# Second layer in seven block products instead of eight, in three passes of 768 tokens, with the split weight sums kept in DRAM

## What was changed

The gate/value product of one chunk is written as a 2 x 2 block product. The weights' blocks are A11, A12 (gate, lower and upper half of the 512 inputs) and A21, A22 (value); the tokens' blocks are B11, B12, B21, B22 (halves of the inputs by halves of a pass of 768 tokens). Seven products of sums replace the eight (Winograd's form of Strassen's scheme), each of 6 matmuls of 384 columns. There are three passes of 768 tokens. One block of work k (36 in all) has 7 products into two banks in turn, seven sums on VectorE, a copy on ScalarE, and the sigmoid, multiplies and splits for two halves of tokens; 18 matmuls of 512 columns for output rows of block k-1 are put between the products. The weight sums are formed on GpSimd and split by ScalarE and VectorE, one block ahead, during the first pass. Each split set is stored in DRAM, and passes two and three load it, into two buffers in turn. The token sums and their splits are made for a whole pass at a time, around the change from one pass to the next. Not shown in the diff: the token differences (GpSimd) and their splits, the output layer's weights (split apart from the rest, partly in the first pass), the first weight set, split during the first layer's last part, and the placing of all of this in SBUF.

```diff
-T2 = 384
+T2, HT = 768, 384
...
+PRODUCTS = ("A11.B11", "S2.T2", "A12.B21", "S3.T3", "S1.T1", "S4.B22", "A22.T4")
+NP = len(PRODUCTS)
+W_BLOCK = (0, 5, 1, 2, 4, 6, 3)
...
+        y_from = (b11, t2, b21, t3, t1, b22, t4)
...
+        w_both = [wbuf[:, at:at + 2 * NP * BLK] for at in (tail, one_at)]
+        w_split = [[both[:, part * NP * BLK:(part + 1) * NP * BLK] for part in range(2)] for both in w_both]
+        w_d = nc.dram_tensor("w_scratch", (C2, P, 2 * NP * BLK), F32, kind="Internal").ap()
...
+        m_banks = [ps_h[:, 0:HT], ps_pt[:, 0:HT]]
...
+            def store_w(k):
+                eng.wait_ge(v_w2lo, k + 1)
+                eng.dma_start(w_d[k, :, :], w_both[k % 2].bitcast(F32)).then_inc(d_w_out[k % 2], 16)
+            def load_w(k):
+                eng.wait_ge(e_m, products_done(k - 2))
+                eng.wait_ge(d_w_out[k % 2], 8 * C2)
+                eng.dma_start(w_both[k % 2].bitcast(F32), w_d[k % C2, :, :]).then_inc(d_w_in[k % 2], 16)
...
+            load_y(1)
+            for k in range(1, C2 - 1):
+                store_w(k)
+                if k + 2 < C2:
+                    load_w2(k + 2)
+            for k in range(C2, NK):
+                v, c = divmod(k, C2)
+                load_w(k)
+                if k == C2:
+                    store_w(C2 - 1)
+                if c in (2, 3):
+                    store_out(v - 1, c - 2)
+                if c == 4 and v + 1 < V2:
+                    load_y(v + 1)
...
+            def weight_sums(k):
+                a11, a12, a21, a22, s1, s2, s4 = (w_from[k % 2][:, i * BLK:(i + 1) * BLK] for i in range(NP))
+                eng.wait_ge(d_w2[k % 2], 16 * (k // 2) + 16)
+                eng.tensor_tensor(s1, a21, a22, ALU.add).then_inc(p_s, 1)
+                eng.wait_ge(p_s, 4 * k + 1)
+                eng.tensor_tensor(s2, s1, a11, ALU.subtract).then_inc(p_s, 1)
+                eng.tensor_tensor(a21, a11, a21, ALU.subtract).then_inc(p_s, 1)
+                eng.wait_ge(p_s, 4 * k + 2)
+                eng.tensor_tensor(s4, a12, s2, ALU.subtract).then_inc(p_s, 1)
...
+            weight_sums(2)
+            for k in range(NK):
+                v, c = divmod(k, C2)
+                a_low(k, 1)
+                a_low(k, 0)
+                if k + 3 < C2:
+                    weight_sums(k + 3)
+                if c in T_CHUNKS and v + 1 < V2:
+                    y_difference(v + 1, T_CHUNKS[c])
...
+            def w2_high(k):
+                eng.wait_ge(p_s, 4 * k + 4)
+                if k == 0:
                     eng.wait_ge(e_o, NH)
+                elif k == 1:
+                    eng.wait_ge(e_y, w1_gone(one_at + 2 * NP * BLK))
                 else:
-                    eng.wait_ge(e_y, (PARTS - 1) * C1 + min(C1, -(-(c + 1) * W2C // W1C)) + CR)
-                src = w2_stage[i % W2_STAGES].rearrange("p (w n) -> p w n", w=3)
-                eng.activation(w2_at(c)[0], src, ACT.Copy).then_inc(a_w2hi, 1)
+                    eng.wait_ge(e_m, products_done(k - 2))
+                    eng.wait_ge(d_w_out[k % 2], 16 * (k // 2))
+                eng.activation(w_split[k % 2][0], w_from[k % 2], ACT.Copy).then_inc(a_w2hi, 1)
...
+            y_out(PARTS - 1, [0, 1])
+            for k in range(NK):
+                v, c = divmod(k, C2)
+                splits = c == C2 - 1 and v + 1 < V2
+                first_copied(k)
+                if k > 0:
+                    a_high(k - 1, 1)
+                    a_high(k - 1, 0)
+                else:
+                    y_out(PARTS - 1, [2, 3])
+                if splits:
+                    y_high(v + 1, 0)
+                sigmoid(k, 0)
+                if k < C2 - 1:
+                    w2_high(k + 1)
+                if splits:
+                    for i in range(1, 4):
+                        y_high(v + 1, i)
+                if v > 0 and c == 0:
+                    store_rows(v - 1, range(4))
+                sigmoid(k, 1)
+                if splits:
+                    for i in range(4, NP):
+                        y_high(v + 1, i)
+                if v > 0 and c == 0:
+                    store_rows(v - 1, range(4, OT))
+            a_high(NK - 1, 1)
+            a_high(NK - 1, 0)
+            store_rows(V2 - 1, range(OT))
...
+            def w2_low(k, part):
+                n = (NP + 1) // 2 * BLK
+                cols = slice(n, NP * BLK) if part else slice(0, n)
+                hi, lo = w_split[k % 2]
+                eng.wait_ge(a_w2hi, k + 1)
+                low = eng.tensor_tensor(lo[:, cols], w_from[k % 2][:, cols], hi[:, cols].bitcast(F32), ALU.subtract)
+                if part:
+                    low.then_inc(v_w2lo, 1)
...
+            def sum_u2(k):
+                eng.wait_ge(e_m, products_done(k, 1))
+                eng.wait_ge(a_m1, k + 1)
+                eng.tensor_tensor(u2_b, m_bank(k, 1), m1_b, ALU.add).then_inc(v_u2, 1)
+            def sum_c11(k):
+                eng.wait_ge(e_m, products_done(k, 2))
+                eng.tensor_tensor(c11_b, m_bank(k, 2), m1_b, ALU.add).then_inc(v_c11, 1)
+            def sum_u3(k):
+                eng.wait_ge(e_m, products_done(k, 3))
+                eng.wait_ge(v_u2, k + 1)
+                eng.tensor_tensor(u3_b, m_bank(k, 3), u2_b, ALU.add).then_inc(v_u3, 1)
+            def sums_u4_c22(k):
+                eng.wait_ge(e_m, products_done(k, 4))
+                eng.tensor_tensor(u4_b, m_bank(k, 4), u2_b, ALU.add).then_inc(v_u4, 1)
+                eng.wait_ge(v_u3, k + 1)
+                eng.tensor_tensor(c22_b, m_bank(k, 4), u3_b, ALU.add).then_inc(v_c22, 1)
+            def sum_c12(k):
+                eng.wait_ge(e_m, products_done(k, 5))
+                eng.wait_ge(v_u4, k + 1)
+                eng.tensor_tensor(c12_b, m_bank(k, 5), u4_b, ALU.add).then_inc(v_c12, 1)
+            def sum_c21(k):
+                eng.wait_ge(e_m, products_done(k, 6))
+                eng.tensor_tensor(c21_b, m_bank(k, 6), u3_b, ALU.add).then_inc(v_c21, 1)
+            def silu(k, half):
+                eng.wait_ge(a_sig[half], k + 1)
+                eng.tensor_tensor(t_b[half], c12_b if half else c11_b, sig_b[half], ALU.mult).then_inc(v_t[half], 1)
+            def gated_value(k, half):
+                eng.wait_ge(v_t[half], k + 1)
+                eng.wait_ge(v_c22 if half else v_c21, k + 1)
+                wait(eng, p_alo[half], k)
+                eng.tensor_tensor(a_b[half], c22_b if half else c21_b, t_b[half], ALU.mult).then_inc(v_a[half], 1)
+            for i in range(2, NP):
+                y_low(0, i)
+            for k in range(NK):
+                v, c = divmod(k, C2)
+                splits = c == C2 - 1 and v + 1 < V2
+                follows = c == 0 and v > 0
+                if follows:
+                    y_low(v, 3)
+                sum_u2(k)
+                if follows:
+                    y_low(v, 4)
+                sum_c11(k)
+                if splits:
+                    y_low(v + 1, 0)
+                silu(k, 0)
+                if follows:
+                    y_low(v, 5)
+                sum_u3(k)
+                if follows:
+                    y_low(v, 6)
+                if splits:
+                    y_low(v + 1, 1)
+                if k < C2 - 1:
+                    w2_low(k + 1, 0)
+                sums_u4_c22(k)
+                if k < C2 - 1:
+                    w2_low(k + 1, 1)
+                if 1 <= k <= C2 - 9:
+                    wo_low(8 + k)
+                if splits:
+                    y_low(v + 1, 2)
+                sum_c12(k)
+                sum_c21(k)
+                silu(k, 1)
+                gated_value(k, 1)
+                gated_value(k, 0)
...
+            def product(k, i):
+                if i == 0:
+                    if k < C2:
+                        eng.wait_ge(v_w2lo, k + 1)
+                    else:
+                        eng.wait_ge(d_w_in[k % 2], 16 * ((k - C2) // 2) + 16)
+                    wait(eng, v_c12, k)
+                elif i == 1:
+                    wait(eng, v_c21, k)
+                else:
+                    eng.wait_ge((a_m1, v_u2, v_c11, v_u3, v_c22)[i - 2], k + 1)
+                v, c = divmod(k, C2)
                 if c == 0:
+                    eng.wait_ge(v_ylo, v * NP + i + 1)
+                w_hi, w_lo = w_split[k % 2]
+                y_hi, y_lo = y_split[i]
+                for d in range(KC // 2):
+                    cols = slice(W_BLOCK[i] * BLK + d * P, W_BLOCK[i] * BLK + (d + 1) * P)
+                    for n, (w, y) in enumerate(((w_hi, y_hi), (w_hi, y_lo), (w_lo, y_hi))):
+                        mm = eng.matmul(m_bank(k, i), w[:, cols], y[:, d, :], start=d == 0 and n == 0,
+                                        stop=d == KC // 2 - 1 and n == 2)
+                mm.then_inc(e_m, 1)
+            def out_pieces(k):
+                v, c = divmod(k, C2)
+                w_hi, w_lo = wo_split[c]
+                def piece(j, n):
+                    t = O_ORDER[j]
```

(220 more changed lines are left out.)

152 lines of the change are left out of this document (49 added, 103 removed).

## The program it belongs to

```python
# 4 sequences x 576 tokens = 2304 tokens, 8 heads of 64
attn = softmax(q @ k.T / 8 + bias) @ v            # bias: small MLP of relative positions, per head
x = attn laid out as (2304, 512)
h = x @ w_in                                      # 512 -> 2048
x = (h - tanh(h)) @ w_out                         # 2048 -> 512
g = x @ w_gate                                    # 512 -> 1536   (second layer)
val = x @ w_val                                   # 512 -> 1536
out = (g * sigmoid(g) * val) @ w_out2             # 1536 -> 512
```

## The kernel as it stood

| | before |
|---|---|
| median of three runs | 1205.53 us |
| the profiled execution: its span in the trace | 1203.5 us |
| PE (TensorE matmul) busy | 1178.2 us, 98% |
| PEld (weight load) busy | 1082.2 us, 90% |
| DVE / ACT / POOL busy | 603.8 / 565.3 / 535.7 us |
| DMA moved | 125.46 MB, mean 104 GB/s |
| chain that ended last | PE 90%, DVE 5%, ACT 2%, issue 1%, POOL 1% |

### Profiler output for the unedited kernel

One profiled execution on the slowest core, in us unless ns is written; L12 is line 12 of the kernel. 1 busy time (PEld: TensorE's weight loads), 2 busy tenths in 40 slices (PEclk: granted clock), 3 DMA queues, 4 the chain that ended last, 5 costly groups with the idle time before them and its releaser, 6 DMA issues.

```text
span 1203.5 us, 20247 instructions
## 1 busy us (share of the span) xinstructions
PE 1178.2 (98%) x7354; PEld 1082.2 (90%) x7354; DVE 603.8 (50%) x1371; ACT 565.3 (47%) x1164; POOL 535.7 (45%) x585
## 2 busy tenths in 40 slices
PE   7789999999999999999999999999999999999998
PEld 4366899999999999999999999999999999999998
DVE  8977888756666666666666444311212112121111
ACT  8987676655565555556555545312212122121211
POOL 2266777665666558777877422111111111111111
PEclk9999999999999999999999999999999999999999
DMA  7798664443444335444544433100000000000000
GB/s 229 219 266 252 217 190 142 139 120 110 122 132 127 103 86 172 139 135 125 169 135 134 142 132 119 39 27 27 27 1 27 27 27 27 1 27 1 27 1 27
DMA packets 77763, 125.46 MB, mean 104 GB/s; under 512 B 17120, under 2 KB 40672, under 8 KB 77664
## 3 DMA queue, kind: packets, MB, share of 16 engines
q1 hardware_dynamic: 77664, 124.16, 34.7%
HBM read 104.07 MB, written 20.05 MB: 103 GB/s over the span
## 4 chain that ended last, share of the span: by engine, by line
PE 90%; DVE 5%; ACT 2%; issue 1%; POOL 1%; DMA 0%; POOLq 0%; DVEq 0%; ACTq 0%
PE ps_y L1571 16%; PE ps_h L1552 15%; PE ps_s L1687 13%; PE ps_y L1698 12%; PE ps_h L1687 6%; PE ps_pt L1687 6%; PE ps_s L1466 6%; PE ps_pt L1523 6%; PE ps_pt L1485 5%; DVE feat L1148 1%; PE ps_pt L1552 1%; DVE feat_third L1148 1%; PE ps_y L1451 1%; PE ps_pt L1495 1%; PE ps_y L1507 1%
## 5 line engine op out<-in xcount | busy, mean ns | idle before, releaser
L791 POOL TENSOR_TENSOR fr<-tanh_b,fr 128x384 fp32r<-128x384 f32 x72 | 73.0, 1014 | 378.1 <-ACT fr L1081 378.1
L1571 PE MATMUL ps_y<-fr,wbuf 128*128 128x384 f32 x1152 | 230.0, 337 | 0.0
L1552 PE MATMUL ps_h<-fr,wbuf 128*128 128x384 f32 x1056 | 206.6, 339 | 0.8 <-DVE g_b L1217 0.4
L1571 PEld LDWEIGHTS ps_y<-fr,wbuf 128*128 128x128 f32 x1152 | 198.2, 188 | 0.8 <-POOL fr L726 0.7
L1552 PEld LDWEIGHTS ps_h<-fr,wbuf 128*128 128x128 f32 x1056 | 181.6, 188 | 2.2 <-DVE g_b L1217 0.9
L852 ACT ACTIVATE prob<-prob,negmax 128x576 f32<-128x576 f32 (+1 forms) x160 | 124.0, 775 | 122.4 <-DVE negmax L1184 121.9
L721 POOL TENSOR_SCALAR prob<-prob,rowinv 128x576 f32<-128x576 f32 (+1 forms) x160 | 134.2, 840 | 86.2 <-DVE rowinv L1195 86.0
L726 POOL TENSOR_TENSOR fr<-g_b,fr 128x384 fp32r<-128x384 f32 x96 | 100.3, 1045 | 138.6 <-ACT fr L883 138.6
L1698 PE MATMUL ps_y<-wbuf,fr 128*128 128x512 f32 x648 | 161.1, 393 | 0.0
L1698 PEld LDWEIGHTS ps_y<-wbuf,fr 128*128 128x128 f32 x648 | 120.5, 188 | 22.1
L1200 DVE TENSOR_TENSOR wbuf<-ps_pt,wbuf 128x512 fp32r<-128x512 f32 (+1 forms) x136 | 91.5, 673 | 51.2 <-ACT wbuf L866 46.8
(11 more groups left out here) (139 smaller groups left out, 1948.4 us busy)
## 6 DMA issues: line engine op xcount, KB each, us to landing
biasb<-bias_scratch SPq DMA_DIRECT2D x64, 288.0 KB, 3.1
raw<-k_t SPq DMA_DIRECT2D x59, 288.0 KB, 3.0
biasb<-bias_scratch SPq DMA_DIRECT2D x64, 216.0 KB, 2.8
bias_scratch<-w_raw SPq DMA_DIRECT2D x72, 144.0 KB, 2.9
biasb<-bias_scratch SPq DMA_DIRECT2D x64, 144.0 KB, 3.0
w_raw<-w_chunks SPq DMA_DIRECT2D x16, 512.0 KB, 5.3
prob<-w_chunks SPq DMA_DIRECT2D x8, 768.0 KB, 4.2
raw<-v_p SPq DMA_DIRECT2D x36, 160.0 KB, 2.3
```

The lines of the kernel that those rows point to most:

```text
L1552: mm = eng.matmul(hidden_bank(u, c)[:, 0:TOK], w[:, cols], x[:, d, :], start=d == 0 and i == 0, stop=d == KC - 1 and i == 2)
L1571: mm = eng.matmul(ps_y[:, d, 0:TOK], w[:, cols], g[c % 2], start=c == 0 and i == 0, stop=c == C1 - 1 and i == 2)
```

## A guess before measuring

The prediction took TensorE, without gaps in the second layer, as the bound: 1205.5 us, less 37 us of matmuls, plus 12 us of losses, gives 1180.5 us. It predicted 1180 us, range 1171 to 1196.

## Timing with the edit

The edit saved 2.8% of the run time.

The kernel after takes 1172.09 us, the median of four runs (1171.26 to 1172.66); the kernel before took 1205.67 us over the four runs that stand beside them. The ratio is 0.9722, with a 95% interval of 0.9708 to 0.9736: 33.6 us, or 2.8%, faster. The span of the profiled execution is 1170.0 us, against 1203.5 us.

A forecast was written before the change was run, and what follows sets the result against it.

The forecast's parts named there:

- 1.03 us for six matmuls: Each of 36 blocks in the second layer loses six 384-column matmuls at 0.171 us each, 37 us in all.
- all added work would hide under a block of 11.4 us: Second layer: the added VectorE, ScalarE and GpSimd work and weight loads fit under each block's remaining 11.4 us of TensorE matmuls.
- The added work itself: Per block: VectorE 6.1 us, plus about 2.1 us in the first pass; ScalarE 1.7 us; GpSimd 2 and some 3 us.
- The path to a slower kernel that the prediction named: Two banks: each of 252 products waits 0.16 us for its bank-freeing sum, 40 us, giving 1209 us; chance of slower 0.06.
- 12 us of losses: Second layer: estimated losses at the entry, block 0, first-pass bank hand-over, changes of pass and end, 12 us together.
- The entry into the second layer: Start of the second layer: five token splits left on VectorE, 1 us each, with sums waiting behind them; 4 us lost.
- block 0: First block of the second layer: no output matmuls to cover its sums; 3 us lost.
- The tight handover of the two result banks: First pass of the second layer: tight hand-over of two banks between products; 2 us lost.
- The two changes of pass: Between the three passes of the second layer: 2 us lost for the two changes.
- The end: End of the second layer: 1 us lost.

## Afterwards

### Why the prediction was right, and which of its terms were too large

The main cause of the measured 33.6 us is that each of the 36 blocks (one group of 128 hidden columns for a pass of 768 tokens) has six 384-column matmuls fewer, while TensorE had no gaps before and has next to none after. Taking just as many matmuls out of the kernel before, and adding nothing, brought 36.6 us (1168.46 against 1205.04 us).

The prediction took 1.03 us for six matmuls, from 117 matmuls in 20 us, and 37 us in all. Their distance in the timeline of the kernel after is 1.04 us. This step held.

It said that all added work would hide under a block of 11.4 us. It does, and by starts a block takes 11.5 us: the first pass, with weight sums and splits, runs 315 matmuls in 60 us and so does the second, where the weights are reloaded instead, and no wait of TensorE is listed from 765 to 1155 us. The added work itself was sized too small: 8.2 us of VectorE and some 5 us of GpSimd to a block of the first pass, where 9.0 and 6.8 us are measured (47.22 and 35.25 us busy in 60 us, the output layer's weight splits included), still under the block. That an engine's busy time is below the block's length was not reason enough, though. With the same instructions, but the output matmuls all behind the seven products, the kernel took 1220.84 us, 48.8 us more: a first-pass block went from 11.5 to 14.0 us, as its seventh product waited for two sums behind a 1.6 us split. The places of the output matmuls give the sums their time. The path to a slower kernel that the prediction named, the handover of two banks at each product, is thus real; here it is covered.

The prediction allowed 12 us of losses, and 3.8 us came, which is why the time fell near the low end of its range (predicted 1180, measured 1172.09). Term by term:

- The entry into the second layer and block 0, its first block, were taken as 4 and 3 us, one after the other. They are one stretch and cost 3.3 us: ten products took 13.7 us instead of 10.4. The late token splits on VectorE mostly run while the first three products, which wait for none of VectorE's sums, are still going. With the weight split of the next block all but left out there, the ten products took 12.3 us.
- The tight handover of the two result banks in the first pass was put at 2 us and costs nothing measurable.
- The two changes of pass were put at 2 us; no wait is listed there. That this holds only because VectorE has room at that point is shown by the kernel that splits the weights again in every pass. It ran its blocks inside the passes at almost full pace, 11.5 to 11.6 us, but lost 12.3 us in all, nearly all of it at the changes of pass, where seven token splits came on top.
- The end was put at 1 us and cost about 0.5 us.

The step that failed is the one that added up each possible wait at its full size: 12 us where 3.8 us came. The order of work in a block had been weighed by how much each engine does, not by when each result is needed.

So the store and reload in DRAM are worth 11 to 12 us, but not by making the blocks cheaper: a reload lands in 7.3 us of the 11.5 us available, and redoing the splits is almost as invisible inside a pass. It keeps VectorE free at the two changes of pass.

### What to carry to other kernels

When the bottleneck engine has no gap, work taken from it is worth its full issue distance (here 0.173 us per matmul of 384 columns, from starts, not the modelled 0.336 us); check first that what replaces it is not only short enough but also in time, since a short urgent operation can stand behind a long one on its engine, as VectorE's sums of 0.55 us did behind a split of 1.6 us. With few result banks, put independent matmuls between the dependent ones: here their place alone was worth 48.8 us. Where work can be done in advance or again, count the load at the busiest place, such as a change of pass, and not the mean.

### What the runs showed of the hardware

A stall of TensorE can cost more than its length. In the kernel that splits the weights in every pass, TensorE was 83% busy from 880 to 890 us and 75% from 890 to 900 us, and the last of its waits there, 2.24 us, ended at 900.20 us. The granted clock was then 0.56 and 0.59 in the next two windows of 2 us, that is mostly the lower level of 1.2 GHz, and full again from 904 us. The same eleven matmuls at the full clock and at the lower one, with the start of the next product:

```profile
885.10 1.32 PE L1871 MATMUL ps_pt<-wbuf 128*128 128x384 f32 x6 [1.38 <-DVE sums L1551]
...
887.43 1.21 PE L1871 MATMUL ps_h<-wbuf 128*128 128x384 f32 x6
...
900.20 2.28 PE L1871 MATMUL ps_h<-wbuf 128*128 128x384 f32 x6 [2.24 <-DVE sums L1551]
...
904.06 1.23 PE L1871 MATMUL ps_pt<-wbuf 128*128 128x384 f32 x6
```

They take 2.33 us and 3.86 us, so the fall cost 1.5 us on top of the wait. Not every wait is followed by one. In the kernel after, the waits of 0.69 and 1.40 us in block 0 were not: the windows from 750 to 760 us show 1.00. With the output matmuls behind the seven products, TensorE waited 1.4 to 1.6 us in each of nine blocks in a row, and the clock fell behind one of these waits alone (0.52 and 0.63 from 852 to 856 us).

GpSimd held VectorE up when both read SBUF. Three rows from two places of the kernel after's timeline, the same VectorE operation by itself and beside GpSimd's token difference:

```profile
959.49 0.56 DVE L1569 TENSOR_TENSOR fr_plain<-sums,fr_plain 128x384 f32<-128x384 f32 x1 [0.59 <-ACT fr_plain L1182]
...
970.70 1.85 POOL L813 TENSOR_TENSOR biasb<-prob 128x768 f32<-128x768 f32 x1
970.99 1.97 DVE L1569 TENSOR_TENSOR fr_plain<-sums,fr_plain 128x384 f32<-128x384 f32 x1 [0.59 <-ACT fr_plain L1182]
```

The multiply with two SBUF inputs took 0.56 us alone and 1.97 us when it began during GpSimd's operation: it ended at 972.96 us, 0.41 us after that one. The sums, which have one input in PSUM, took 0.54 to 0.56 us throughout, also in the first pass, where GpSimd is 59% busy. The Trainium skill, page "SBUF — State Buffer", section "Who interferes with whom", says that a VectorE instruction with two SBUF inputs contends with a GpSimd instruction that reads SBUF, that the order of issue decides which of the two has to wait, and that a VectorE instruction with at most one SBUF input, outside the two-port modes, does not contend. The trace agrees on each count: 1.97 against 0.56 us for the multiply that came second, and 0.54 to 0.56 us unchanged for the sums.

These delays cost the kernel nothing, as they fall where TensorE has other matmuls to do. With the output matmuls behind the seven products, the same overlap (1.94 us beside 1.83 us) made TensorE wait 1.56 us in each of four blocks of the second pass.
